# Three-stage attention and MLP kernel: zero products at the head, and small copies moved between engines and in order

**Profiler page.** How to read it: one execution, slowest core, us unless ns; L and a number is a source line. 1 busy time by engine, 2 the same in 40 slices (tenths; PEclk the granted TensorE clock), 3 DMA queues, 4 the chain that set the end, 5 groups by cost and what they waited for, 6 DMA issues and landing times.

```text
span 448.2 us, 8017 instructions
## 1 busy us (share of the span) xinstructions
PE 432.2 (96%) x3292; PEld 368.7 (82%) x3292; DVE 185.6 (41%) x418; ACT 164.9 (37%) x358; POOL 68.5 (15%) x69
## 2 busy tenths in 40 slices
PE   0999999999899999999999999999999999999997
PEld 0788988889789988989888888888888888888885
DVE  6677468884576367542342442210111111111110
ACT  1586137774874248762222222231111113111112
POOL 4386300000001406101533330000000000000000
PEclk9999999999999999999999999999999999999999
DMA  8985027702346045000243210001000002000002
GB/s 250 254 222 152 3 70 228 197 2 62 76 123 225 2 120 163 2 3 1 74 138 133 79 47 2 0 29 66 0 1 0 0 1 94 1 0 0 1 0 94
DMA packets 25348, 32.68 MB, mean 73 GB/s; under 512 B 14720, under 2 KB 14736, under 8 KB 25312
## 3 DMA queue, kind: packets, MB, share of 16 engines
q1 hardware_dynamic: 24656, 29.57, 22.9%
q0 software_dynamic: 656, 2.60, 2.1%
HBM read 25.87 MB, written 3.15 MB: 65 GB/s over the span
## 4 chain that ended last, share of the span: by engine, by line
PE 89%; ACT 4%; DVE 3%; DMA 1%; SPq 1%; issue 0%; DVEq 0%; ACTq 0%
PE ps L950 21%; PE ps L951 21%; PE ps L949 21%; PE ps L1022 5%; PE ps L904 4%; PE ps L1003 4%; PE ps L931 3%; PE ps L988 2%; PE ps L917 2%; PE ps L943 2%; PE ps L990 2%; ACT probs L514 2%; DMA vT<-in_v_cols 1%; PE ps L1030 1%; SPq L310 1%; DVE neg_max L752 1%
## 5 line engine op out<-in xcount | busy, mean ns | idle before, releaser
L800 DVE SCALAR_TENSOR_TENSOR h_lo<-ps,h_hi 128x512 fp32r<-128x512 f32 x48 | 33.2, 692 | 142.3 <-ACT h_hi L553 141.5
L553 ACT ACTIVATE h_hi<-ps 128x512 fp32r<-128x512 f32 x48 | 28.7, 597 | 145.3 <-PE ps L951 145.0
L951 PE MATMUL ps<-h_hi,w2b_lo 128*128 128x512 f32 x156 | 61.4, 394 | 0.0
L950 PE MATMUL ps<-h_lo,w2b_hi 128*128 128x512 f32 x156 | 61.3, 393 | 0.0
L949 PE MATMUL ps<-h_hi,w2b_hi 128*128 128x512 f32 x156 | 60.7, 389 | 0.0
L950 PE MATMUL ps<-y_lo,wf_hi 128*128 128x512 f32 x96 | 38.1, 397 | 0.0
L949 PE MATMUL ps<-y_hi,wf_hi 128*128 128x512 f32 x96 | 38.0, 396 | 0.0
L904 PE MATMUL ps<-k_win,q_bd 128*128 128x120 f32 x192 | 27.9, 292 | 10.4 <-DVE k_win L648 10.4
L951 PE MATMUL ps<-y_hi,wf_lo 128*128 128x512 f32 x96 | 38.0, 395 | 0.0
L950 PEld LDWEIGHTS ps<-h_lo,w2b_hi 128*128 128x128 f32 x156 | 29.3, 188 | 7.2
L949 PEld LDWEIGHTS ps<-h_hi,w2b_hi 128*128 128x128 f32 x156 | 29.3, 188 | 7.0
(11 more groups left out here) (135 smaller groups left out, 852.1 us busy)
## 6 DMA issues: line engine op xcount, KB each, us to landing
v_win<-in_v_rows SPq DMA_DIRECT2D x24, 195.0 KB, 3.2
stage<-in_w_up SPq DMA_DIRECT2D x8, 512.0 KB, 3.9
w_stage<-in_w_down SPq DMA_DIRECT2D x16, 256.0 KB, 4.1
kT<-in_k_cols SPq DMA_DIRECT2D x8, 400.0 KB, 5.6
q_bd<-in_q_tiles SPq DMA_DIRECT2D x48, 64.0 KB, 4.0
vT<-in_v_cols SPq DMA_DIRECT2D x8, 384.0 KB, 5.5
q_b<-q_a SPq DMA_DIRECT2D x16, 192.0 KB, 3.2
out_t<-out_sb SPq DMA_DIRECT2D x11, 256.0 KB, 2.0
```

Source lines behind the costliest of these rows:

```text
L553: nc.scalar.activation(h_hi[:, n % 2, :], bank(4 + n % 2), ACT.Relu).then_inc(h_hi_made, 1)
L800: nc.vector.scalar_tensor_tensor(h_lo[:, n % 2, :], bank(4 + n % 2), 0.0, h_hi[:, n % 2, :], ALU.max, ALU.subtract).then_inc(h_ready, 1)
L950: mm(out, w_hi, x_lo, start=False, stop=False, skip_group_check=True)
L951: return mm(out, w_lo, x_hi, start=False, stop=stop, skip_group_check=True)
```

**Starting point.**

| what | value |
|---|---|
| time, median of three runs | 450.41 us (450.18 to 450.90) |
| the profiled execution: its time, its span | 449.95 us, 448.2 us |
| busy share of PE, DVE, ACT, POOL | 96%, 41%, 37%, 15% |
| DMA in the first three slices of 11.2 us | 250, 254, 222 GB/s |
| PE's longest waits | 10.4 us before the first scores (DVE k_win), 0.8 us in two (ACT v_win), 0.5 us in one (DVE y_lo) |
| GpSimd: split of the fourth projection weight ends | 33.3 us (31.49 + 1.83) |
| first product that reads a projection weight | 42.42 us |
| a 512-column product inside a row of them, on the chain | 0.23 us |

**Reference program.**

```python
# 8 heads of 64; block 32, window 16
k_sum, v_sum = blocks(k).max(axis=3), blocks(v).mean(axis=3)
s = concat(where(|i-j| < 16, scale*q@k.T, -1e9), scale*q@k_sum.T + log(32))
x = softmax(s) @ concat(v, v_sum)
# four experts, each causal attention over all tokens; gate keeps the top two
w = softmax(top2(x @ w_gate))
x = sum_e w[e] * (softmax(causal(scale * (x@wq[e]) @ (x@wk[e]).T)) @ (x@wv[e]) @ wo[e])
# token mixing and MLP
u = x + (x.T @ U @ V).T
out = u + relu(u @ w_ch1) @ w_ch2
```

**Modification.**

- TensorE runs 64 products of zeros (128x128 by 128x256, bf16) into bank 7 before its first scores, on a tile that VectorE's first instruction clears.
- ScalarE runs one exponential on that tile, and makes the key windows of the first two tiles, which VectorE made.
- The block sums of the first pair of value columns of batch 0 are made by GpSimd as a tree of additions; VectorE keeps the other three pairs.
- GpSimd's loads of the first two projection weights wait for the last value columns; before, the first waited for the last key columns.
- ScalarE copies the summary rows from PSUM into slot 0 alone; GpSimd copies them from there into slots 1 and 2, in both batches.
- At the end of batch 0 ScalarE's order was: exponential of batch 1's tile 2, Y's first copy, summary rows. It is now: summary rows, Y's first copy, exponential.

The diff, without the declaration of three semaphores:

```diff
--- before.py
+++ after.py
@@ -45,6 +45,8 @@
 Q_RING = 4
 V_RING = 3
 T_RING = 3
+WARM = 64
+EARLY = 2
 
 
 UNITS = NI * E
@@ -116,6 +118,8 @@
         y_lo = sb("y_lo", [P, 2, TOK], F32R)
         g_cat = sb("g_cat", [P, 2, P], F32R)
 
+        warm = sb("warm", [P, 2 * P], BF16)
+        first_exp = sb("first_exp", [P, 1], F32)
         key_max = sb("key_max", [P, PAIRS, NBLK], F32)
         v_sums = sb("v_sums", [P, 2, 2, KEYS], F32)
         neg_row_max = sb("neg_row_max", [P, 2, PAIRS], F32)
@@ -367,6 +371,7 @@
                 sp.dma_start(out_t[c, :, TT * tile:TT * tile + TT], out_block(n)).then_inc(stored[n % 3], 16)
             for s in range(3):
                 sp.wait_ge(stored[s], 16 * (NTT * KC // 3))
+            sp.wait_ge(table_loaded, 1)
 
 
         @block.gpsimd
@@ -406,10 +411,34 @@
                 src, _, _, width = items[i]
                 pool.dma_start(stage[:, i % 2, 0:width], src).then_inc(first_loaded[i % 2], 16)
 
-            pool.wait_ge(keys_loaded[PAIRS - 1], 16)
+            tree = y_all[:].rearrange("p i e d -> p (i e d)")[:, 0:S // 2].rearrange("p (n k) -> p n k", n=NBLK)
+
+            def first_value_sums():
+
+                rows = vT[:, 0, :].rearrange("p (n k) -> p n k", k=BLOCK)
+                pool.wait_ge(sums_zeroed, 1)
+                pool.wait_ge(vcols_loaded[0], 16)
+                step(nc.gpsimd.tensor_tensor(tree, rows[:, :, 0:BLOCK // 2], rows[:, :, BLOCK // 2:BLOCK], ALU.add))
+                k = BLOCK // 4
+                while k > 1:
+                    step(nc.gpsimd.tensor_tensor(tree[:, :, 0:k], tree[:, :, 0:k], tree[:, :, k:2 * k], ALU.add))
+                    k //= 2
+                step(nc.gpsimd.tensor_tensor(v_sums[:, 0, 0, WK:KEYS].unsqueeze(2), tree[:, :, 0:1], tree[:, :, 1:2],
+                                             ALU.add))
+                pool.sem_inc(sums_made, 1)
+
+            first_value_sums()
+            pool.wait_ge(vcols_loaded[PAIRS - 1], 16)
             load_item(0)
-            pool.wait_ge(vcols_loaded[PAIRS - 1], 16)
             load_item(1)
+            def copy_summary_rows(b):
+                pool.wait_ge(summary_values, b * V_RING + 1)
+                for slot in range(1, V_RING):
+                    nc.gpsimd.tensor_copy(v_win[WK:KEYS, slot, :, 0:D], v_win[WK:KEYS, 0, :, 0:D]
+                                          ).then_inc(summary_values, 1)
+                    pool.wait_ge(summary_values, b * V_RING + slot + 1)
+
+            copy_summary_rows(0)
             for i, (_, hi, lo, width) in enumerate(items):
                 pool.wait_ge(first_loaded[i % 2], 16 * (i // 2 + 1))
                 step(nc.gpsimd.tensor_copy(hi, stage[:, i % 2, 0:width]))
@@ -436,6 +465,7 @@
             step(nc.gpsimd.tensor_copy(u_tok[:].rearrange("p t (n r) -> p t n r", n=4),
                                        u_stage.rearrange("p (t r) -> p t r", t=NI).unsqueeze(2).to_broadcast([P, NI, 4, RANK])))
             pool.sem_inc(mixing_made, 1)
+            copy_summary_rows(1)
 
             pool.wait_ge(scores_done, B * NT)
             pool.wait_ge(local_pv_done, B * NT)
@@ -465,6 +495,10 @@
         def _(act):
             copy = ACT.Copy
 
+            def early_window(t):
+                nc.scalar.activation(k_win[:, t, :, 0:WK], kT[:, :, QT * t:QT * t + WK], copy, scale=SCALE
+                                     ).then_inc(early_windows, 1)
+
             def local_exp(b, t):
                 act.wait_ge(row_max_made, b * NT + (t + 1))
                 if t >= 2:
@@ -482,10 +516,9 @@
                 nc.scalar.activation(probsT[0:KEYS, t % 2, 0:PAIRS * P], bank(2 + t % 2)[0:KEYS, :], copy
                                      ).then_inc(probsT_ready, 1)
 
-            def summary_rows(b, s):
-                if s == 0:
-                    act.wait_ge(sums_done, b + 1)
-                nc.scalar.activation(v_win[WK:KEYS, s, :, 0:D], bank(7)[WK:KEYS, :].rearrange("p (h d) -> p h d", h=H),
+            def summary_rows(b):
+                act.wait_ge(sums_done, b + 1)
+                nc.scalar.activation(v_win[WK:KEYS, 0, :, 0:D], bank(7)[WK:KEYS, :].rearrange("p (h d) -> p h d", h=H),
                                      copy).then_inc(summary_values, 1)
 
             def x_high(b, t):
@@ -559,14 +592,20 @@
                     act.wait_ge(stored[n % 3], 16 * (n // 3))
                 nc.scalar.activation(out_block(n), bank(acc_bank(tile, c)), copy).then_inc(copied, 1)
 
+            act.wait_ge(warm_zeroed, 1)
+            nc.scalar.activation(first_exp[:], warm[:, 0:1], ACT.Exp).then_inc(table_loaded, 1)
+            for p in range(PAIRS):
+                act.wait_ge(keys_loaded[p], 16)
+            for t in range(EARLY):
+                early_window(t)
             for b in range(B):
                 for step in range(NT + 6):
                     if 0 <= step - 6 < NT:
                         x_high(b, step - 6)
                     if b > 0 and step in (3, 4):
                         y_high(b - 1, step - 2)
-                    if 3 <= step < 3 + V_RING and not (b > 0 and step == 3):
-                        summary_rows(b, step - 3)
+                    if b == 0 and step == 3:
+                        summary_rows(b)
                     if 0 <= step - 2 < NT and not (b > 0 and step == 2):
                         local_evacuate(b, step - 2)
                     if step < NT and not (b > 0 and step < 3):
@@ -598,9 +637,9 @@
                     for j in range(3):
                         y_high(b, j)
                 else:
+                    summary_rows(b + 1)
+                    y_high(b, 0)
                     local_exp(b + 1, 2)
-                    y_high(b, 0)
-                    summary_rows(b + 1, 0)
 
             act.wait_ge(pv_done, B * UNITS)
             for tile in range(NTT):
@@ -623,6 +662,7 @@
         @block.vector
         def _(dve):
 
+            nc.vector.memset(warm[:], 0.0).then_inc(warm_zeroed, 1)
             for s in range(Q_RING):
                 nc.vector.memset(q_bd[:, s, :, :], 0.0).then_inc(queries_zeroed, 1)
             nc.vector.memset(v_sums[:], 0.0).then_inc(sums_zeroed, 1)
@@ -646,7 +686,8 @@
                 if b > 0:
                     dve.wait_ge(scores_done, b * NT)
                 nc.vector.tensor_scalar_mul(k_win[:, s, :, WK:KEYS], key_max[:], SCALE).then_inc(summary_keys, 1)
-                key_window(b, s)
+                if b > 0:
+                    key_window(b, s)
 
             def value_sums(b, p):
                 dve.wait_ge(vcols_loaded[p], (b + 1) * 16)
@@ -806,8 +847,6 @@
             first_keys(0, 1)
             for b in range(B):
                 for step in range(NT + 6):
-                    if step == 0 and b == 0:
-                        value_sums(b, 0)
                     if step < NT and not (b > 0 and step < 3):
                         local_max(b, step)
                     if b > 0 and step in (3, 4):
@@ -893,7 +932,10 @@
             def local_scores(b, t):
                 s = t % Q_RING
                 pe.wait_ge(q_loaded[s], b * (32 * NT // Q_RING) + 32 * (t // Q_RING + 1))
-                pe.wait_ge(kwin_ready, b * NT + (t + 1))
+                if b == 0 and t < EARLY:
+                    pe.wait_ge(early_windows, t + 1)
+                else:
+                    pe.wait_ge(kwin_ready, b * NT + (t + 1) - EARLY)
                 if t >= 2:
                     pe.wait_ge(probs_ready, b * NT + (t - 1))
                 else:
@@ -1096,6 +1138,10 @@
                         last.then_inc(acc_done, 1)
                 if m < NM - 1:
                     last.then_inc(ff_done, 1)
+
+            pe.wait_ge(warm_zeroed, 1)
+            for _ in range(WARM):
+                mm(bank(7, 0, 2 * P), warm[:, 0:P], warm[:], start=True, stop=True)
 
             pe.wait_ge(band_made, 1)
             pe.wait_ge(vwin_ones, 1)
```

More of the change, by code:

```diff
@@ L263, in build @@
         swapped = [sem(f"swapped{e}") for e in range(E)]
-        pool_step, queries_zeroed, band_made, ident_made, sums_zeroed, causal_made, mixing_made, before_made = names(
-            "pool_step queries_zeroed band_made ident_made sums_zeroed causal_made mixing_made before_made")
+        warm_zeroed, table_loaded, early_windows, pool_step, queries_zeroed, band_made, ident_made, sums_zeroed, causal_made, mixing_made, before_made = names(
+            "warm_zeroed table_loaded early_windows pool_step queries_zeroed band_made ident_made sums_zeroed causal_made mixing_made before_made")
         vwin_ones, vexp_ones, weights_split, wo_split, prep_split = names(
```

**Forecast.** Bound by the head, up to the first value product, and two short waits at batch 1's start; TensorE without a gap between. 1.5 + 0.2 + 1.1 = 2.8 us, 2.7 kept: 447.7 us, range 446.3 to 449.3.

**Outcome.** The kernel now needs 0.96% less time.

The changed kernel took 446.56 us (446.16 to 446.85, four runs) against 450.65 us for the kernel before in the same comparison; the ratio is 0.9904, 95% interval 0.9884 to 0.9923, so faster by about 4.1 us. The profiled execution took 446.45 us with a span of 444.7 us, 3.5 us less than before's 448.2.

The account below looks back on a forecast made before the run.

Parts of the forecast that it names:

- the head: Start of the kernel up to the first product of probabilities and values: 1.5 us from traffic plus 0.2 us.
- The boundary: Start of batch 1: waits of 0.53 and 0.60 us before the first two value products should go, 1.1 us.
- The head's traffic: Before the first value product: moving the 386 KB weight load behind the last value columns takes 1.5 us off the path.
- The landing stays the gate: In the head: value columns' landing still gates despite VectorE free earlier; only 0.2 us for zero products and moved sum.
- the fear that slow zero products would hold up the first scores: Head: zero products stay slow, end near 15.8, first scores start 5.4 us later; 453.3 us; slower overall given 0.05.
- Nothing waits for the later weights: Projection weights split some 3 us later, but first reader comes at 42.4 and fourth split ended at 33.3: no cost.

**Why the prediction was right, and where it was not.**

Forecast was 447.7 us with a range of 446.3 to 449.3; the kernel took 446.56 us, 4.1 us less than before. The direction and the range held, near the range's fast end, but the forecast of 2.7 us was short, because one of three causes was not in it, and one step in it was wrong. That the range held is in part luck: in the traces the head gave 0.7 us less than forecast (1.0 for 1.7) and the MLP 1.24 us that nobody had forecast.

- **Main cause, as measured.** Three gains of similar size. In the traces: 1.0 us in the head up to the first value product (20.05 to 19.05), 1.27 us at the start of batch 1, and 1.24 us in the MLP. The boundary's gain is two waits that are gone, the MLP's comes from the addresses of its tiles, and the head's from value columns that land earlier together with a VectorE that is free earlier. In times: the boundary alone made the kernel before faster by 1.15 us (449.63 against 450.78), two unused tiles alone by 1.1 us (449.68 against 450.76); what is left of 4.1 us, some 1.8 us, is the head, where the trace has 1.0. The totals scatter too much to tell the two apart, and the profiled execution of the kernel before, at 449.95 us, was 0.7 us below that kernel's median.
- **The boundary (forecast 1.1 us, from waits of 0.53 and 0.60 us): right, and slightly small.** With the order of the copies and GpSimd's copies changed alone, both waits were gone and the stretch was 1.28 us shorter. The sum took the bare waits; the second value product followed the first after 2.34 us in place of 3.01, which is 0.67.
- **The head's traffic (forecast 1.5 us from moving a weight load of 386 KB, at 250 GB/s, behind the value columns): the direction held, the size was too large, and it was not enough by itself.** What the chain named as the last columns was the third of four pairs. It landed 0.99 us earlier in the changed kernel. Of the missing 0.5 us, 0.14 is the queue of loads, which moved behind the new first memset (9.47 to 9.61). The rest cannot be read from one pair of traces, as the landing scatters: it was between 15.0 and 16.3 in traces with the weights behind the columns, and in three with the weights ahead it was 16.0, 16.3 and, at the latest, 15.8. With the weight load moved alone the kernel took 450.23 us against 450.78: about half a microsecond, inside the uncertainty. With it put back in the changed kernel the pair landed at 17.27, and the kernel lost more than half of its gain in nine of ten runs.
- **"The landing stays the gate, so 0.2 us for the zero products and for the sum moved to GpSimd": the step that failed.** With the zero products left out, the changed kernel took 447.78 us against 446.56, 1.2 us more by the medians of four runs each, whose ranges overlap slightly. In that trace VectorE was occupied until 15.95, 0.9 us past the moment (15.02) at which the changed kernel starts its third sum; the columns also landed late there (16.25), so the 1.2 us are not all the zero products' own. There were two gates within 0.1 us of each other in the kernel before: the landing at 15.99, and VectorE, whose key window ended at 15.93 (15.58 + 0.35) behind a row maximum that slow score products had delayed. The chain of waits names only the one that came last. Moving one leaves the other: with the weights moved alone, the sum started at 15.49 straight behind VectorE's own work, not behind a DMA. The changed kernel moved both, with score groups of 1.12 us in place of 2.04. And with fast products and the weight load put back, the kernel took 450.36 us, 3.8 us more than the changed one: in the trace 2.31 us in the head and 1.46 us to a lower clock behind it. VectorE in the trace of the kernel before:

```profile
15.00 0.66 DVE L667 TENSOR_REDUCE neg_row_max<-ps 128x4 f32<-128x480 f32 x1 [0.31 <-PE ps L907]
15.58 0.35 DVE L662 TENSOR_SCALAR k_win<-kT 128x384 f32<-128x384 f32 x1
...
16.02 0.95 DVE L655 TENSOR_REDUCE v_sums<-vT 128x24 f32<-128x768 f32 x1
```

- **The clock.** The zero products ended at 10.07 us (1.06 + 9.01), 0.33 us before the first scores at 10.40, so the fear that slow zero products would hold up the first scores was not met; eight score products then took 1.12 us, where they took 2.04 us at the same place before. Only the durations show the slower state there: the granted clock in the rows of the kernel before reads 1.00 for 10.40 to 14.80 too. The Trainium skill, "TensorE: Matmul & The Clock Gate", section "What's actually happening", has the array at 1.2 GHz after idling and at 2.4 GHz when it has been busy; these durations agree with it, and so does the run with the weight load put back, where TensorE worked 2.05 of 5.25 us and the granted clock then read 0.50 between 21.30 and 24.00 us.
- **"Nothing waits for the later weights": right.** The fourth split ended at 36.16 us (34.25 + 1.91), and the first product that reads a projection weight started at 41.01, without idle time. In the kernel before that product started at 42.05; the 42.42 of the table and the 42.4 of the forecast are the second row of such products on the chain.
- **What was missing: the MLP, 1.24 us.** The two new tiles (516 bytes per partition) lie in SBUF ahead of the MLP's weights and hidden values and shift them; Y's two parts lie ahead of the new tiles and stay. With two unused tiles at that place and not one instruction changed, the kernel before went from 224.53 to 223.28 us between its first and last hidden block; with the new tiles placed last, the changed kernel went from 223.29 back to 224.53, and took 447.79 us in place of 446.56. That is within 0.1 us of the forecast of 447.7, which had no such term. The prediction read only the instructions of the diff; its declarations were a change too.

Three things stay open. Which of the MLP's tiles has to lie where was not tried. The head's share cannot be split exactly, since the first value product came at 19.05 in one and at 19.50 in another trace with the changed head, and at 20.05, 20.14 and 20.45 in three traces with the old one. And the sum on GpSimd and the early work on ScalarE (key windows, one exponential) were not tried alone; the first scores started at 10.40 in place of 10.44.

**What to carry to other kernels.**

When a chain of waits names one releaser, look at when the engine that it released became free: if that was within a few tenths of a microsecond, there are two gates, and a fix of one can leave the other in its place. Here moving the load alone gained half a microsecond, and speeding up the products without moving it gained nothing in the head. Count a new tile as a change of every address behind it; before crediting a gain of some tenths of a per cent to an idea, run the old kernel with the tile declared and unused. And compare the pace of parts that the diff does not touch: here it was the same to 0.02 us from trace to trace with the same addresses, and it showed what 450-us totals with a scatter of 1 us could hardly show.

**What the runs showed of the hardware.**

- TensorE's pace depended on where its tiles lie in SBUF. Three kernels with the addresses of before and one that was given them back had 224.52 to 224.53 us for the hidden blocks, the four others 223.28 to 223.30, all at a granted clock of 1.00. A block is 40 ns longer in the slow layout. About 27 ns of this lie in seven products in a row, from the one that starts about 0.25 us after ScalarE begins to write the high part. About 12 ns lie in the six products that make the next hidden block; for these only the stationary operand (wf) has moved, and ScalarE, VectorE and GpSimd are idle beside them. The last three of the twelve products that use a block take 226.6 to 226.7 ns in both layouts. ScalarE (0.60 us) and VectorE (0.69 us) took equally long in both. A stretch of the kernel before that lies inside such a row of six (length, busy us of PE, PEld, DVE, ACT, POOL, granted clock, DMA share, GB/s):

```profile
332.60:333.80 1.20, 1.20 (x7) 0.97 (x6) 0.00 (x0) 0.00 (x0) 0.00 (x0) 1.00 0.00 0
```

The Trainium skill, "SBUF — State Buffer", section "SBUF: two separate sides", has TensorE's port never waiting for another engine. For the 12 ns this case agrees: no other engine works there, so another engine's access is not behind them, and they depend on addresses all the same. For the 27 ns no run here shows whether another engine's access or TensorE's own pattern is behind them.

- A gap in TensorE's work cost more than itself: with TensorE at work in 2.05 of 5.25 us, 2.31 us were lost in the head, and 1.46 us more behind it, at a mean granted clock of 0.83 over 9.95 us.
- The landing of the same 384 KB loads, issued within 0.01 us of the same time, differed by 1.2 us between two traces (15.00 and 16.25); later loads of other queries and rows went out up to 1.3 us apart in the two.
